# Routing around the last two attention tiles in a new order, 0/1 factors of the ranks in one-pass format, slot softmax one expert later

### Which function is being tuned?

```python
def _attn_ref(r, k, v, w, u):                    # r, k, v: (4, 8, 768, 48)
    for t in range(S):
        cur = np.einsum('bhd,bhe->bhde', u[None] * kt, vt)
        y[:, :, t] = np.einsum('bhd,bhde->bhe', rt, state + cur)
        state = w[None, :, :, None] * state + np.einsum('bhd,bhe->bhde', kt, vt)

def _moe_ref(x, w_skip, w_gate, w1, w2):         # x: (3072, 384), 8 experts, F = 1024
    do_compute = x @ w_skip > 0
    xc = x[do_compute]
    logits = xc @ w_gate
    e_idx = np.argmax(logits, axis=1)
    gate_w = softmax(logits)[np.arange(len(xc)), e_idx]
    for e in range(E):                           # mask = e_idx == e
        h = np.maximum(xc[mask] @ w1[e], 0.0)
        y[mask] = gate_w[mask, None] * (h @ w2[e])
    out[do_compute] = xc + y

def _moe2_ref(x, phi, w1, w2):                   # 8 experts of 4 slots
    logits = x @ phi
    slot_input = softmax(logits, axis=0).T @ x
    for e in range(E):
        h = np.maximum(slot_input[e] @ w1[e], 0.0)
        slot_out[e] = h @ w2[e]
    return softmax(logits, axis=1) @ slot_out
```

### Which lines change?

- Ranks: the 0/1 array of choices is held as float32r, with float32r copies of the all-ones and triangular matrices; the matmuls of the 0/1 factors use these. The matmul of the running totals stays in float32.
- choose(3) stands within tile 22, ahead of its state update; before, at the end of that tile. one_hot(3) stands after add_own(22) in tile 23; before, right behind the masking of tile 23's products.
- Behind the loop: add_own(23) comes first, then weigh(3) and place(3), then mask(2), which stood within tile 23.
- The last pair's gate matmuls write to the other PSUM bank of the pair p_A and don't wait for place(3). The transposes of the first 16 tiles' masked logits come before ranks(4), and fill matmuls of this stretch are 2, 4, 5; before 3, 5, 5.
- The copy of the 0/1 array to PSUM is left out for groups 3 and 4.
- The softmax over slots: maximum and subtraction at slot expert 2 (before 1), the exponential at 3 (2), the row sum at 4 (2), the transposes and their copies at 5 (4).
- The scaled slot outputs are written in two halves, and each half is folded when it is there.

```diff
--- before.py
+++ after.py
@@ -155,6 +155,8 @@
             blank = overlay(early, "blank", [P, W])
             xT = [overlay(early, f"xT{i}", [P, KD, P]) for i in range(4)]
             gT = [overlay(early, f"gT{i}", [P, P]) for i in range(2)]
+            ones_r = overlay(early, "ones_r", [P, P], f32r)
+            upper_r = overlay(early, "upper_r", [P, P], f32r)
         high_home = sb("high_home", [P, 2 * MAT])
         pw = tabs[:, 0:NP * C].rearrange("p (n c) -> p n c", c=C)
         qw = tabs[:, NP * C:2 * NP * C].rearrange("p (n c) -> p n c", c=C)
@@ -188,7 +190,8 @@
         lgs = sb("lgs", [P, NT, NG])
         g_ls = sb("g_ls", [P, GMAX, E])
         g_ex = sb("g_ex", [P, GMAX, E])
-        oh = sb("oh", [P, GMAX, E])
+        oh_r = sb("oh", [P, GMAX, E], f32r)
+        oh = oh_r[:, :, :].bitcast(fp32)
         tot = [sb(f"tot{i}", [P, E]) for i in range(2)]
         g_rk = sb("g_rk", [P, GMAX, E])
         big = sb("big", [P, GMAX])
@@ -384,10 +387,10 @@
         p_gT, p_gB = p_u[:, 256:256 + C], p_u[:, 384:384 + C]
 
         def p_pair(i):
-            return p_A[0][:, 0:C] if i == LAST else p_gT
+            return p_A[1][:, 0:C] if i == LAST else p_gT
 
         def p_pair_back(i):
-            return p_A[0][:, C:2 * C] if i == LAST else p_gB
+            return p_A[1][:, C:2 * C] if i == LAST else p_gB
 
         p_tot = p_yT[:, 0:E]
         IN_LOOP = 3
@@ -885,10 +888,10 @@
 
                     act.wait_ge(HT_mm, e - 1)
                 nc.scalar.activation(hs[e % 2], bank[2 + e % 2][:, 0:F // 4], ACT.Relu).then_inc(hs_ready, 1)
-                if e == 2:
+                if e == 3:
                     act.wait_ge(csub_ready, 1)
                     nc.scalar.activation(cc, cc, ACT.Exp).then_inc(c_ready, 1)
-                if e == 4:
+                if e == 5:
                     for i, (lo, hi) in enumerate(((0, 4), (4, G4))):
                         act.wait_ge(cT_mm, i + 1)
                         nc.scalar.activation(cT[:, lo:hi, :], bank[i][:, 0:(hi - lo) * P].rearrange("p (g t) -> p g t", t=P),
@@ -999,10 +1002,11 @@
             def one_hot(q):
                 lo, hi = GROUPS[q]
                 n, side = hi - lo, q % 2
-                V.tensor_tensor(oh[:, 0:n, :], io("rev").unsqueeze(1).to_broadcast([P, n, E]), g_first[:, 0:n].unsqueeze(2).to_broadcast([P, n, E]),
+                V.tensor_tensor(oh_r[:, 0:n, :], io("rev").unsqueeze(1).to_broadcast([P, n, E]), g_first[:, 0:n].unsqueeze(2).to_broadcast([P, n, E]),
                                 ALU.is_equal).then_inc(oh_ready, 1)
                 dve.wait_ge(oh_ready, q + 1)
-                V.tensor_copy(oh_own[:, 0:n, :], oh[:, 0:n, :])
+                if q < IN_LOOP:
+                    V.tensor_copy(oh_own[:, 0:n, :], oh[:, 0:n, :])
                 link(V.tensor_reduce(g_add, oh[:, 0:n, :].rearrange("p c e -> p e c"), AX, ALU.add))
                 V.tensor_tensor(tot[1 - side][:, :], tot[side][:, :], g_add, ALU.add).then_inc(cum_ready, 1)
 
@@ -1056,14 +1060,16 @@
                     dve.wait_ge(A_mm, 2 * t + j + 1)
                     V.tensor_tensor(am[:, j * HALF:(j + 1) * HALF, :], p_A[j][:, :].rearrange("p (h c) -> p h c", c=C),
                                     upper[:, :].unsqueeze(1).to_broadcast([P, NP, C]), ALU.mult).then_inc(am_ready, 1)
-                if t == NT - 1:
-                    one_hot(IN_LOOP)
                 if t + 1 < NT:
                     scale_r(t + 1)
+                if t == NT - 2:
+                    choose(IN_LOOP)
                 if t % NC + 1 < NC:
                     state(t)
                 if t >= 1:
                     add_own(t - 1)
+                if t == NT - 1:
+                    one_hot(IN_LOOP)
                 dve.wait_ge(rku_ready, 2 * t + 2)
                 link(V.tensor_reduce(dg, rku[t % 2][:, :, :], AX, ALU.add))
                 dve.wait_ge(v_in[t % 3], 16 * (t // 3 + 1))
@@ -1074,14 +1080,18 @@
                     dve.wait_ge(consts_ready, 2)
                     link(V.tensor_copy(iota_f[:, :], iota_i[:, :]))
                     link(V.tensor_copy(rev_own, io("rev")))
+                    V.tensor_copy(ones_r[:, :], ones[:, :])
+                    V.tensor_copy(upper_r[:, :], upper[:, :])
                     link(V.tensor_copy(xt[:, :, IC], io("tok")))
                 for piece, step in ((choose, 2), (one_hot, 3), (weigh, 4), (place, 5), (spill, 5), (mask, 7)):
                     q = group_of(t, step)
-                    if q is not None and (q < IN_LOOP or piece is choose):
+                    if q is not None and q < IN_LOOP and (q, piece) != (IN_LOOP - 1, mask):
                         piece(q)
+            add_own(NT - 1)
             weigh(IN_LOOP)
             place(IN_LOOP)
-            add_own(NT - 1)
+            mask(IN_LOOP - 1)
+            V.sem_inc(masked, 1)
             spill(IN_LOOP)
             mask(IN_LOOP)
             choose(IN_LOOP + 1)
@@ -1093,7 +1103,6 @@
             dve.wait_ge(total_mm, 1)
             link(V.tensor_reduce(most[:, :], p_tot, AX, ALU.max))
             V.tensor_single_scalar(ov_flag[:, :], most[:, :], float(T1), ALU.is_gt).then_inc(flag_ready, 1)
-            V.sem_inc(masked, 1)
             mask(IN_LOOP + 1)
 
             V.sem_inc(masked, 1)
@@ -1271,18 +1280,19 @@
                     dve.wait_ge(den_mm, 1)
                     link(V.tensor_scalar_add(den[:, :], bank[0][:, 0:1], EPS))
                     link(V.reciprocal(srec[:, :], den[:, :]))
-                if e == 1:
+                if e == 2:
 
                     dve.wait_ge(lt_in, 16)
                     link(V.tensor_reduce(rmx[:, :], cc, AX, ALU.max))
                     V.tensor_tensor(cc, cc, rmx[:, :].unsqueeze(2).to_broadcast([P, NT, NSL]), ALU.subtract).then_inc(csub_ready, 1)
-                if e == 2:
+                if e == 4:
                     dve.wait_ge(c_ready, 1)
                     link(V.tensor_reduce(rsum[:, :], cc, AX, ALU.add))
                     link(V.tensor_scalar_add(rsum[:, :], rsum[:, :], EPS))
                     V.reciprocal(rc[:, :], rsum[:, :]).then_inc(rc_ready, 1)
             dve.wait_ge(O_mm, E)
-            V.tensor_scalar(osb, bank[7][:, 0:DM], srec[:, 0:1], None, ALU.mult).then_inc(osb_ready, 1)
+            for cols in (slice(0, DM // 2), slice(DM // 2, DM)):
+                V.tensor_scalar(osb[:, cols], bank[7][:, cols], srec[:, 0:1], None, ALU.mult).then_inc(osb_ready, 1)
             dve.wait_ge(orep_mm, 2)
             V.tensor_copy(s_rep[:, DM // 2:DM], bank[5][:, 0:DM // 2]).then_inc(s_ready, 1)
             for t in range(1, NT, 2):
@@ -1362,6 +1372,12 @@
                 pe.wait_ge(gT_ready, i + 1)
                 T.transpose(p_pair_back(i), gT[i % 2][:, :], ident[:, :]).then_inc(pair_back, 1)
 
+            def logit_tiles(gs):
+                for g in gs:
+                    last = T.transpose(bank[2 + g // 4][:, g % 4 * P:(g % 4 + 1) * P],
+                                       Lm[:, 4 * g:4 * g + 4, :].rearrange("p t s -> p (t s)"), ident[:, :])
+                return last
+
             def ranks(q):
 
                 n = GROUPS[q][1] - GROUPS[q][0]
@@ -1372,9 +1388,9 @@
                 T.matmul(p_rank(q), ones[:, :], tot[q % 2][:, :].unsqueeze(1).to_broadcast([P, n, E]), start=True, stop=False)
                 pe.wait_ge(oh_ready, q + 1)
                 for j in range(n - 1):
-                    T.matmul(p_rank(q)[:, (j + 1) * E:], ones[:, :], oh[:, j, :].unsqueeze(1).to_broadcast([P, n - 1 - j, E]),
+                    T.matmul(p_rank(q)[:, (j + 1) * E:], ones_r[:, :], oh_r[:, j, :].unsqueeze(1).to_broadcast([P, n - 1 - j, E]),
                              start=False, stop=False)
-                T.matmul(p_rank(q), upper[:, :], oh[:, 0:n, :].rearrange("p c e -> p (c e)"), start=False,
+                T.matmul(p_rank(q), upper_r[:, :], oh_r[:, 0:n, :].rearrange("p c e -> p (c e)"), start=False,
                          stop=True).then_inc(rank_mm, 1)
 
             transpose_r(0)
@@ -1436,10 +1452,12 @@
             x_T(NT - 2)
             x_T(NT - 1)
             gate_pair(LAST - 1)
-            pe.wait_ge(pos_ready, IN_LOOP + 1)
             gate_pair(LAST)
             pair_T(LAST - 1)
             pair_T(LAST)
+            pe.wait_ge(masked, 1)
+            pe.wait_ge(lg_ready, NT)
+            logit_tiles(range(4)).then_inc(lmT_mm, 1)
             ranks(IN_LOOP + 1)
             pe.wait_ge(cum_ready, len(GROUPS))
             T.matmul(p_tot, ones[:, :], tot[len(GROUPS) % 2][:, :], start=True, stop=True).then_inc(total_mm, 1)
@@ -1454,21 +1472,13 @@
                         last = T.transpose(o[:, m * P:m * P + n], xg[0:n, e, m, kk * P:(kk + 1) * P], ident[0:n, 0:n])
                 last.then_inc(xgT_mm, 1)
 
-            def logit_tiles(gs):
-                for g in gs:
-                    last = T.transpose(bank[2 + g // 4][:, g % 4 * P:(g % 4 + 1) * P],
```

(13 more changed lines are left out.)

### What does the profiler show before the change?

One profiled execution on the slowest core, in us unless ns is written; L12 is line 12 of the kernel. 1 busy time (PEld: TensorE's weight loads), 2 busy tenths in 40 slices (PEclk: granted clock), 3 DMA queues, 4 the chain that ended last, 5 costly groups with the idle time before them and its releaser, 6 DMA issues.

```text
span 372.1 us, 9543 instructions
## 1 busy us (share of the span) xinstructions
PE 344.6 (93%) x3891; PEld 297.1 (80%) x3891; DVE 230.7 (62%) x517; ACT 159.9 (43%) x349; POOL 116.1 (31%) x139
## 2 busy tenths in 40 slices
PE   5899999999999998698999999999999999899970
PEld 5788788888888886577999999999999998654450
DVE  6576668677877878565666666666676661414170
ACT  1154445444534664215545455555555551112060
POOL 2787356648837944440002020202020202200000
PEclk9999999999999999779999999999999999999996
DMA  7799999979645610139999595455536459999459
GB/s 128 152 224 275 249 267 245 239 188 234 137 95 118 143 34 35 46 92 262 384 365 338 179 339 181 163 186 160 194 138 209 145 193 363 395 392 391 171 177 332
DMA packets 109644, 79.61 MB, mean 214 GB/s; under 512 B 78894, under 2 KB 102719, under 8 KB 109600
## 3 DMA queue, kind: packets, MB, share of 16 engines
q1 hardware_dynamic: 103744, 72.62, 64.8%
q10 hardware_dynamic: 3808, 3.67, 3.3%
q0 software_dynamic: 2048, 2.70, 2.0%
HBM read 68.15 MB, written 13.51 MB: 219 GB/s over the span
## 4 chain that ended last, share of the span: by engine, by line
PE 80%; DVE 10%; DMA 4%; issue 2%; ACT 1%; POOL 0%; DVEq 0%; ACTq 0%; POOLq 0%
PE bank L1591 17%; PE bank L1632 17%; PE bank L1389 7%; PE bank L1417 5%; PE bank L1357 3%; PE bank L1410 3%; PE bank L1424 3%; PE bank L1325 3%; PE bank L1316 2%; PE bank L1698 2%; PE bank L1335 2%; DMA bT_area<-slot_logits 2%; PE bank L1346 2%; DVE am L1057 2%; PE bank L1301 2%
## 5 line engine op out<-in xcount | busy, mean ns | idle before, releaser
L673 POOL DMA_INDIRECT slot_logits<-Lg,idu x16 | 15.3, 953 | 145.6 <-DVE Lg L1180 143.1
L1591 PE MATMUL bank<-xgTp_low,w1p_high 128*128 128x224 f32 x192 | 53.8, 280 | 1.6 <-issue 1.6
L1632 PE MATMUL bank<-hTp_high,w2p_low 128*128 128x224 f32 x192 | 53.3, 278 | 0.0
L1632 PE MATMUL bank<-hTp_low,w2p_high 128*128 128x224 f32 x192 | 52.7, 275 | 0.0
L1591 PE MATMUL bank<-xgTp_high,w1p_high 128*128 128x224 f32 x192 | 52.6, 274 | 0.0
L1591 PE MATMUL bank<-xgTp_high,w1p_low 128*128 128x224 f32 x192 | 52.6, 274 | 0.0
L1632 PE MATMUL bank<-hTp_high,w2p_high 128*128 128x224 f32 x192 | 52.4, 273 | 0.0
L1159 DVE TENSOR_TENSOR w2p_low<-w2s,w2p_high 128x1536 fp32r<-128x1536 f32 x16 | 28.1, 1754 | 32.2 <-ACT w2p_high L734 32.2
L1057 DVE TENSOR_TENSOR am<-bank,upper 128x512 f32<-128x512 f32 x48 | 30.9, 686 | 23.7 <-PE bank L1389 23.6
L1591 PEld LDWEIGHTS bank<-xgTp_low,w1p_high 128*128 128x128 f32 x192 | 36.8, 192 | 1.8 <-issue 1.8
L1632 PEld LDWEIGHTS bank<-hTp_high,w2p_low 128*128 128x128 f32 x192 | 36.8, 192 | 0.6 <-issue 0.6
(11 more groups left out here) (224 smaller groups left out, 708.7 us busy)
## 6 DMA issues: line engine op xcount, KB each, us to landing
w1s<-in_moe_w_dram SPq DMA_DIRECT2D x8, 1536.0 KB, 7.1
w2s<-in_moe_w_dram SPq DMA_DIRECT2D x8, 1536.0 KB, 6.8
home<-in_moe_w_dram SPq DMA_DIRECT2D x5, 1536.0 KB, 15.7
rin<-in_r_dram SPq DMA_DIRECT2D x48, 96.0 KB, 3.3
kin<-in_k_dram SPq DMA_DIRECT2D x24, 192.0 KB, 4.0
vin<-in_v_dram SPq DMA_DIRECT2D x24, 192.0 KB, 3.6
out_dram<-home SPq DMA_DIRECT2D x11, 384.0 KB, 4.1
w1s<-in_moe_w_dram SPq DMA_DIRECT2D x6, 512.0 KB, 4.9
```

Of the source, the lines that this page charges most:

```text
L673: g.indirect_dma_start(out=l_d, out_offset=bass.IndirectOffsetOnAxis(ap=idu[e % 2][j][0:n, :], axis=0), in_=Lg[0:n, j, e, :], in_offset=No ...
L1591: last = T.matmul(bank[2 + f // 2][:, (f % 2) * T1:(f % 2 + 1) * T1], w1p[part_w][:, kk, f * P:(f + 1) * P], xgTp[part_x][:, kk, :], start ...
L1632: last = T.matmul(out_y, w2p[part_w][:, f, kk * P:(kk + 1) * P], hTp[part_h][:, f, :], start=(f == 0 and i == 0), stop=(f == NF - 1 and i ...
```

### What were the times without the change?

| | before |
|---|---|
| median of 3 runs | 373.47 us (372.6 to 374.37) |
| profiled execution, its own time | 373.88 us |
| span in the profile | 372.1 us |
| mean granted TensorE clock | 0.976 |
| busy PE / DVE / ACT / POOL | 344.6 / 230.7 / 159.9 / 116.1 us |
| chain that ended last, by engine | PE 80%, DVE 10%, DMA 4%, issue 2%, ACT 1% |
| attention loop | to about 147 us |
| end of routing, first sums of the slots | about 147 to 171 us |
| routed experts | about 171 to 320 us |
| slot experts / output | about 327 to 353 / 353 to 372 us |

### What was predicted before the run?

The change was taken to act where TensorE runs without pause or stands on one short wait: 1.6 + 1.1 - 0.1 + 1.1 = 3.7 us of 373.47, thus 369.8 us, range 367.9 to 372.2.

### Faster or slower?

The kernel now needs 0.81% less time.

| | before | after |
|---|---|---|
| median, 12 executions each | 373.86 us (372.52 to 375.05) | 370.7 us (368.91 to 372.29) |
| ratio | 1 | 0.9919 (0.9903 to 0.9936) |
| span in the profile | 372.1 us | 367.6 us |
| mean granted clock in the profile | 0.976 | 0.980 |

By the ratio the change is 3.0 us faster (0.81% of 373.86); the medians themselves differ by 3.2 us. The two profiles differ by 4.5 us, as the profiled execution of after is one of its faster ones. After's executions fall in two groups by their mean granted clock: 6 of 12 at 0.973 to 0.976 take 370.6 to 372.3 us, and 6 at 0.980 to 0.984 take 368.9 to 369.5 us, but for one of 371.2.

A forecast was written before the change was run, and what follows sets the result against it.

The forecast's parts named there:

- Ranks, forecast 1.6 us: Three rank steps in the loop: one pass instead of two, TensorE going straight on, saves 1.8 us, counted as 1.6.
- Order of routing, forecast 1.0 us net: Last tiles: add_own first and a dropped copy gain 1.1 us over the scatter; choice ahead of tile 22's state loses 0.1.
- strongest way to the other side: Into the first expert: fewer fills, longer gathered-row wait keep TensorE's clock low, ending at 374.5 us; chance of slower 0.04.
- The slot path counts nothing: Logit tiles leave the slot path, about 3 us, uncounted: rows' transposes already wait 0.63 us for DMA, so scatter decides.
- Slot experts, forecast 1.1 us: Slot experts: the 0.84 us activation wait goes; outputs by halves cut 0.74 us before the fold by about 0.3; together 1.1.

### Why was the prediction right in its size and direction, and where steps of it missed?

The forecast was 369.8 us, 3.7 us faster, made up of 1.6 us from the ranks, 1.1 us less 0.1 us from the order around the last tiles, and 1.1 us from the slot experts. Measured were 370.7 us and a ratio of 0.9919 (0.9903 to 0.9936), 3.0 us faster.

The main cause of the outcome is the one-pass format (float32r) of the ranks' 0/1 factors. Put alone into the kernel before it gave 371.22 us, ratio 0.9940 (0.9916 to 0.9964), or 2.2 us of the 3.0. The new order alone gave a ratio of 1.0000 (0.9968 to 1.0031), the slot part alone 0.9988 (0.9965 to 1.0011). What the order is worth beside the other two parts wasn't measured, as no run left out the order alone.

- **Ranks, forecast 1.6 us: right.** The step said that a matmul of the rank step takes half the records and that TensorE runs straight on into the next tile. A six-tile step went from 1.51 to 0.82 us and a four-tile step from eight records to four (1.07 to 0.59 us). The three steps in the loop thus save 1.9 us; the forecast added them to 1.8 and counted 1.6 without a reason for the difference. With that format alone the last tile's score matmuls started at 140.04 us, where three profiles with float32 ranks had 141.42 to 141.71. The ratio's 2.2 us is more than that because all executions of it had the higher mean clock (0.979 to 0.981), and 14 of 30 of the kernel before had 0.975 to 0.977; at like clock the medians are 371.2 and 372.7.
- **Order of routing, forecast 1.0 us net: the path was right, its worth was not.** The step said that the own term (a row's product with its own key and value) of the last tile added first brings the last choice and the gathered rows about 1.1 us forward. With the new order alone, the places of the last group came 1.12 us earlier (154.91 against 156.03 in a profile of the old order with gate matmuls at like clock) and the first expert's matmuls 1.43 us earlier (168.47 against 169.90). The step left out what the clock then does, which the prediction named as its strongest way to the other side. In the profile of the order alone the granted clock was 0.57 of full (a mix of 1.2 and 2.4 GHz) in 168 to 172 us, the beginning of the first expert, and the routed experts took 1.6 us longer. Half of its executions (6 of 12, mean clock 0.971 to 0.975, median 375.1) took 373.1 to 375.9 us, the others (median 371.9) 371.1 to 372.8; the kernel before had medians of 372.7 in its upper clock group and 374.0 in its lower. So without fill the order gained about 0.8 us in the upper clock group and lost about 1.1 us in the lower: none in the median. With fill matmuls around the first transposes of gathered rows all 12 executions had 0.979 or more and none took over 373.57 us, but their median, 373.05, was no better than the 372.8 of the kernel before at like clock, so a worth of 0.8 us isn't confirmed. The same code can meet either clock at one place: 24 gate matmuls took 2.83 us in the profile of before and 1.62 us in that of a kernel that is like it up to the slot experts. The Trainium skill names in "TensorE: Matmul & The Clock Gate", part 1, a slow state of 1.2 GHz and a fast one of 2.4 GHz, and says that one kernel shows other numbers of slow matmuls from run to run; this case agrees by the two times just given.
- **"The slot path counts nothing": wrong before the change, right after it.** The step said that moving the transposes of the slot logits gains nothing, since the transposes of the gathered rows already waited 0.63 us for their DMA. That wait stands on a row of weight loads; the matmuls of TensorE went on without a pause, with the sums over unrouted rows to 168.42 us and the rows' transposes from 168.35. In that profile the chain that ended last runs from 157.75 us through the transposes of the slot logits, the fill matmuls and the sums, so there the slot path ended last. The gathers started 1.07 us earlier with the new order alone (163.00 against 164.07), and the first expert 1.43 us: the other 0.36 us, by this estimate, are the slot path's. With only the addition of the last tile's own term moved forward, the two figures are 0.60 and 0.99 us. After the change the sums started at 158.78 us instead of 164.33 and the matmuls waited 1.20 us for the rows, so there the scatter path decides, as forecast. The last scatter of group 3 ended at 153.65 us and the first of group 4 started 0.30 us later, the usual space between two: GpSimd is the next limit.
- **Slot experts, forecast 1.1 us: right in their stretch, mis-sized in the whole.** Alone, the stretch from the slot inputs to the fold fell from 27.55 to 26.44 us, 1.11 us. In the whole change it fell by 0.78 us: the last slot expert's weights landed at 342.23 us and its matmuls started at 342.28, 0.31 us later than their pace allowed. The output stretch then took 18.40 us where it had taken 17.76. It took 18.4 us too in the profile with the ranks alone, and 17.8 with the order alone; what sets it in an execution wasn't found.
- **The gain in the two profiles, 4.5 us, would mislead.** Some 1.3 us of it is the gate matmuls at 1.2 GHz before (2.83 us) and at 2.4 GHz after (1.53 us), and the old order runs them fast in some executions too (1.62 us).

That the total came within 0.9 us of the forecast is in part luck: the ranks gave more than their term, by the mean clock of their executions, and the order, of which 1.0 us was expected, gave nothing alone.

What stays open: whether the order gains anything once the clock is held up. The order with the fill measured 0.9990 (0.9972 to 1.0008), which allows between 1.0 us gained and 0.3 us lost. The whole change with the fill measured 0.9896 (0.9874 to 0.9918) with executions of 368.35 to 369.82 us; the whole without it had 6 of 12 at 370.6 us or more with a mean clock of 0.973 to 0.976, and one of 371.2 us at 0.980.

### What carries over to other kernels?

Work taken out of a stretch where TensorE runs without pause is worth most of its time, here 1.4 to 1.7 of 1.9 us. Of work moved around waits, ask also what TensorE does just before the next long stretch of matmuls, since a fall of its clock there can cost more than the wait gave. Read the mean granted clock of every execution before the profiles are compared, as two profiles of like code differed here by 1.2 us in one group of matmuls; but look also where in the profile the clock fell, as one with a high mean (0.981) had the fall in the first expert. An idle time on the row of weight loads is no wait of TensorE while its matmuls go on: follow the chain. And when one path is cut, look at what stands just behind it: here it was the queue of scatters, which then ran back to back, and a weight load, which cost 0.31 us in one profile.

### What did the runs show of the hardware?

- The same instructions around the last tiles ran at either clock from one execution to the next: 24 gate matmuls took 2.83 us in one and 1.62 us in another.
- In all eight profiles, of every kernel here, the granted clock was 0.50 for some 3 to 7 us between 151 and 164 us, around the transposes of the slot logits.
- A float32r matmul with 8 to 48 columns left one record in the trace and a float32 one two; the six-tile step fell from 1.51 to 0.82 us.
- In the profiles in which TensorE's clock fell in the first expert it cost 1.6 us there, as seen with the order alone and with add_own alone.
- One issue of a gather on the SyncE queue took 2.04 us, where its neighbours took 0.34 to 0.52 us; the cause wasn't found.
- The stretch from the fold to the end took between 17.8 and 18.4 us in the eight profiles.
